# A delta-rule attention and two feed-forward stages on one core: transposition moved ahead of the state's change, a second bank for the first two Gram products, last places in two steps

### Which function is being tuned?

```python
# attention: q, k, v (4, 8, 768, 48), beta (4, 8, 768)
k_n = k / (norm(k) + 1e-6)
for t in range(S):
    y[:, :, t] = q_t @ state
    v_old = k_t @ state
    state += beta_t * outer(k_t, v_t - v_old)
# experts: x (3072, 384), E = 8, F = 1024
do_compute = x @ w_skip > 0
e_idx = argmax(x @ w_gate); gate_w = softmax(x @ w_gate)[e_idx]
x[do_compute] += gate_w * (relu(x @ w1[e]) @ w2[e])     # e = e_idx of the row
# last layer: d_ff = 2048
h = relu(x @ w_in); out = (h * h) @ w_out
```

### What does the change do?

- In step i, the transposition of the second half of piece i+2 is issued ahead of the change of the state (32 small products) and not behind it.
- For pieces 0 and 1 the second half of the Gram products and of the transposition use the bank `mb` in place of `gA`, so that they no longer wait for the first half's copies. VectorE drains both halves of piece 1 one behind the other, and a sum of squares is put behind them.
- Steps -1 and 0 issue 12 and 8 turns in place of 20 each. Step 23 has three new turns into `gA` ahead of the logits.
- GpSimd places the fifth batch of tokens with two indirect DMAs in step 22 and two in step 23, where it was four in step 22. Its subtraction for `w_lo` is put behind the placement and, in step 24, behind the issue of the indirect load of rows.
- The exponentials of the gates, and the VectorE work on them, are moved from step 23 to step 24.

```diff
+        def gram_bank(j, half):
+            return mb if j < 2 and half == 1 else gA
...
 # GpSimd
-                if post:
-                    part = slice((i - 1) * W_PART, i * W_PART)
-                    pool.wait_ge(w_hi_done, i)
-                    pool.tensor_tensor(w_lo[:, part], raw_w[:, n], w_hi[:, part].bitcast(F32),
-                                       ALU.subtract).then_inc(w_lo_done, 1)
                 if 6 <= i < PAIRS - 2:
                     place_tokens((i - 6) // 4, ((i - 6) % 4,))
-                elif i == PAIRS - 2:
-                    place_tokens(BATCHES - 2, range(B))
+                elif i in (PAIRS - 2, PAIRS - 1):
+                    place_tokens(BATCHES - 2, range(2) if i == PAIRS - 2 else range(2, B))
                 elif i == PAIRS:
...
+                if post:
+                    part = slice((i - 1) * W_PART, i * W_PART)
+                    pool.wait_ge(w_hi_done, i)
+                    pool.tensor_tensor(w_lo[:, part], raw_w[:, n], w_hi[:, part].bitcast(F32),
+                                       ALU.subtract).then_inc(w_lo_done, 1)
...
 # ScalarE: transposed(half) reads gram_bank(i + 2, half)
-                if i == PAIRS - 1:
+                if i == PAIRS:
                     exponents(0)
...
 # VectorE: gram_drain(half) reads gram_bank(j, half)
                     gains(1)
-                    squared_sums(4)
...
                 if gram:
                     gram_drain(0)
+                if o == 0:
+                    gram_drain(1)
+                    squared_sums(4)
...
-                if gram:
+                if gram and o != 0:
                     gram_drain(1)
...
-                if i == PAIRS - 1:
+                if i == PAIRS:
                     gates_last(0)
...
 # TensorE, in gram_of(1) and transposes(1), which write gram_bank(j, half)
-                    else:
+                    elif j >= 2:
                         pe.wait_ge(ba_done[0], j + 1)
...
-                    else:
+                    elif j >= 2:
                         pe.wait_ge(tin_ready[0], j + 1)
...
-                def first_turns(n):
+                def first_turns(n, m):
                     if i in (-1, 0):
-                        turns_beside(n)
+                        turns_beside(m if i == 0 else n)
...
 # the five calls of a step: (4) each before; (3, 0), (0, 2), (3, 0), (3, 3), (3, 3) after
...
+                if i == PAIRS - 1:
+                    turns_in(gA[:], 3)
                 if lg:
                     logits()
...
+                if gram:
+                    transposes(1)
                 if post and i <= PAIRS - 2:
                     state_change()
-                if gram:
-                    transposes(1)
```

More of the change, by code:

```diff
@@ L476, in transposed @@
                     act.wait_ge(tr_full[half], i + 3)
-                    copy(act, T[:, (i + 2) % TS, halves[half]].rearrange("p h t -> p (h t)"), gA[:], tin_ready[half])
+                    copy(act, T[:, (i + 2) % TS, halves[half]].rearrange("p h t -> p (h t)"), gram_bank(i + 2, half)[:],
+                         tin_ready[half])
                 if o % 4 == 2 and o < PAIRS - 2:
@@ L729, in gram_drain @@
                         last = dve.scalar_tensor_tensor(
-                            out=BA[:, j % BAB, h], in0=gA[:, P * k:P * (k + 1)],
+                            out=BA[:, j % BAB, h], in0=gram_bank(j, half)[:, P * k:P * (k + 1)],
                             scalar=gain[:, at:at + 1], in1=cst[:, C_UP:C_UP + P], op0=ALU.mult, op1=ALU.mult)
@@ L922, in gram_of @@
                         of = kq[of_state(b), j % KQB, h]
-                        last = pe.matmul(gA[quadrant(b), P * (h % G):P * (h % G + 1)], of[:, 0:CH], of, start=True, stop=True)
+                        last = pe.matmul(gram_bank(j, half)[quadrant(b), P * (h % G):P * (h % G + 1)], of[:, 0:CH], of, start=True, stop=True)
                     last.then_inc(g_full[half], 1)
@@ L935, in transposes @@
                         pe.wait_ge(ba_done[1], j + 1)
-                    else:
+                    elif j >= 2:
                         pe.wait_ge(tin_ready[0], j + 1)
                     for k, h in enumerate(range(H)[halves[half]]):
-                        last = pe.matmul(gA[:, P * k:P * (k + 1)], TT[:, j % TTS, h], ident_h[:], start=True, stop=True)
+                        last = pe.matmul(gram_bank(j, half)[:, P * k:P * (k + 1)], TT[:, j % TTS, h], ident_h[:],
+                                         start=True, stop=True)
                     last.then_inc(tr_full[half], 1)
@@ L1026, in logits @@
                     last.then_inc(lg_full, 1)
-                def first_turns(n):
+                def first_turns(n, m):
                     if i in (-1, 0):
-                        turns_beside(n)
+                        turns_beside(m if i == 0 else n)
                 if ahead:
                     level_x(o, 0)
-                first_turns(4)
+                first_turns(3, 0)
                 if inverse:
@@ L1049, in body @@
                     level_tu(o, 0)
-                first_turns(4)
+                first_turns(0, 2)
                 if i == PAIRS:
@@ L1068, in body @@
                     level_tu(o, 1)
-                first_turns(4)
+                first_turns(3, 3)
+                if i == PAIRS - 1:
+                    turns_in(gA[:], 3)
                 if lg:
```

### What did one profiled run look like?

The page is one execution under the profiler, slowest core; times in us unless marked ns, Lnnn a source line. Parts: engine busy times, 40 slices in busy tenths (PEclk is TensorE's granted clock), DMA queues, the critical chain, the costliest instruction groups (busy, mean ns, idle before and its releaser), DMA issues.

```text
span 931.9 us, 27494 instructions
## 1 busy us (share of the span) xinstructions
PE 886.8 (95%) x11686; PEld 691.1 (74%) x11687; DVE 540.5 (58%) x1073; ACT 453.4 (49%) x815; POOL 335.5 (36%) x312
## 2 busy tenths in 40 slices
PE   8899999899899998999999999999999999999998
PEld 4689888888889886899999888955555555555554
DVE  4676767767677563356456577887354454444333
ACT  5566666666666663344554443464333333333332
POOL 4656666666667644545655600110010010000000
PEclk9999999999999997999999999999999999999999
DMA  9144334543523422155646540020020010200200
GB/s 276 36 123 123 110 116 123 160 134 104 170 83 106 118 60 49 31 207 186 246 174 223 192 150 1 1 69 1 1 68 1 16 53 1 69 1 1 68 1 34
DMA packets 39936, 85.78 MB, mean 92 GB/s; under 512 B 9774, under 2 KB 30300, under 8 KB 37520
## 3 DMA queue, kind: packets, MB, share of 16 engines
q1 hardware_dynamic: 36752, 78.81, 26.8%
q0 software_dynamic: 3072, 5.32, 1.7%
HBM read 67.68 MB, written 18.21 MB: 92 GB/s over the span
## 4 chain that ended last, share of the span: by engine, by line
PE 54%; DVE 3%; ACT 1%; issue 1%; DVEq 0%
PE acc L1887 19%; PE h L1866 19%; PE h L1772 7%; PE acc L1786 6%; PE h L1793 1%; PE t L1846 1%; DVE w_in_rest_a L1644 1%; DVE sqr L1726 0%; DVE w_lo L1541 0%; PE t L1759 0%; DVE w_in_lo_a L1651 0%; ACT w_out_hi_a L1465 0%; DVE hl L1731 0%; ACT w_hi L1408 0%; DVE xl L1594 0%
## 5 line engine op out<-in xcount | busy, mean ns | idle before, releaser
L1726 DVE SCALAR_TENSOR_TENSOR sqr<-h,relu 128x512 f32<-128x512 f32 x96 | 66.3, 691 | 121.5 <-ACT relu L1486 121.1
L1486 ACT ACTIVATE relu<-h 128x512 f32<-128x512 f32 x96 | 57.3, 597 | 151.4 <-PE h L1866 151.2
L1392 POOL TENSOR_TENSOR rows_in<-rows_in,row_scale 128x1536 f32<-128x1536 f32 x5 | 13.7, 2748 | 266.5 <-DVE row_scale L1627 266.5
L1731 DVE TENSOR_TENSOR hl<-sqr,hh 128x512 f16<-128x512 f32 (+1 forms) x96 | 70.4, 734 | 51.8 <-ACT hh L1488 51.8
L1488 ACT ACTIVATE hh<-sqr 128x512 f16<-128x512 f32 (+1 forms) x96 | 60.5, 630 | 81.5 <-DVE sqr L1726 81.5
L392 POOL TENSOR_TENSOR Br<-BA,cst 128x512 f16<-128x512 f32 x48 | 66.2, 1380 | 41.5 <-DVE BA L729 41.4
L427 ACT ACTIVATE TT<-t 128x512 f16<-128x512 f32 x120 | 71.4, 595 | 1.6 <-PE t L901 1.5
L1408 ACT ACTIVATE w_hi<-raw 128x1024 fp32r<-128x1024 f32 x54 | 54.9, 1053 | 24.1 <-DMA raw<-wts 21.8
L729 DVE SCALAR_TENSOR_TENSOR BA<-gA,gain,cst 128x128 f32<-128x128 f32 x192 | 53.8, 342 | 14.5 <-PE gA L923 14.4
L399 POOL TENSOR_TENSOR TT<-Br,near 128x512 f16<-128x512 f16 x48 | 55.6, 1157 | 3.8
L923 PE MATMUL gA<-kq 48*64 48x128 f32 x768 | 52.8, 277 | 3.8 <-DVE BA L729 2.3
(11 more groups left out here) (231 smaller groups left out, 2488.2 us busy)
## 6 DMA issues: line engine op xcount, KB each, us to landing
raw<-wts SPq DMA_DIRECT2D x18, 1536.0 KB, 6.8
kq<-kqT SPq DMA_DIRECT2D x24, 448.0 KB, 4.0
R<-kv SPq DMA_DIRECT2D x24, 384.0 KB, 4.1
x_rows<-xs SPq DMA_DIRECT2D x48, 192.0 KB, 3.4
rows_in<-x_rows SPq DMA_DIRECT2D x8, 768.0 KB, 5.1
kn<-k_rows SPq DMA_DIRECT2D x24, 192.0 KB, 2.7
out<-rows_out SPq DMA_DIRECT2D x24, 192.0 KB, 1.9
raw_w<-first_w SPq DMA_DIRECT2D x24, 128.0 KB, 3.2
```

The costliest lines, as they stand in the source:

```text
L1486: act.activation(relu[:, f % 2], hb[f % 2][:], ACT.Relu, scale=HIDDEN if t else 1.0).then_inc(m_relu, 1)
L1726: dve.scalar_tensor_tensor(out=sqr[:, f % 2], in0=hb[f % 2][:], scalar=0.0, in1=relu[:, f % 2], op0=ALU.max, op1=ALU.mult).then_inc(m_sqr, 1)
L1731: dve.tensor_tensor(lo, sqr[:, f % 2], hi, ALU.subtract).then_inc(m_lo, 1)
```

### How fast was the old version?

| | |
|---|---|
| median of 3 runs | 933.53 us |
| the profiled execution | 933.7 us, span 931.9 us |
| TensorE busy | 886.8 us, 95% |
| VectorE busy | 540.5 us, 58% |
| ScalarE busy | 453.4 us, 49% |
| GpSimd busy | 335.5 us, 36% |

### What happened to the run time?

The edit saved 2.4% of the run time.

The changed kernel takes 909.38 us (median of 4 runs, 908.22 to 910.50) against 932.25 us for the kernel before (median of 4 runs, 929.37 to 934.21). The ratio is 0.9757, with a 95% interval of 0.9724 to 0.9790: 2.4% faster. The profiled execution took 908.48 us, its span is 906.7 us, 25.2 us shorter than the span before.

What follows compares the result with a forecast made beforehand. The prediction took TensorE to set the pace of the repeating steps. Savings of 14.7 us there, 3.5 at the start and 5 at the end sum to 23.2 us: 933.5 - 23.2 = 910.3 us, range 904 to 917 us.

Steps and rivals of the forecast that it cites:

- The size per step: Repeating steps: TensorE's 0.78 us wait for ScalarE's copy nearly goes; 0.7 us less in each of 21 steps, 14.7 us.
- That the other engines follow: Repeating steps: the other engines, busy for 64% to 70%, were expected to follow a step shorter by 0.7 us.
- The start, 3.5 us: First steps: 20 of 40 turns go, near 0.25 us each; GpSimd's four passes limit the gain to 3.5 us, not 5.
- The last steps, 5 us: End: shorter waits for `Er` and the rows, a better granted clock, less up to 0.7 us for new turns; together 5 us.
- less than 2 us: End, 356 to 372 us: the granted clock of 0.72 should stay nearer to 1.00, worth less than 2 us.
- The experts' stage should only begin earlier: Experts' stage, behind the last steps: it was expected only to begin earlier; no gain or loss of its own was counted.
- The slower case, about 940 us: Some repeating steps: granted clock falls, 30 us more on top of a lost gain; slower by over 0.5% had chance 0.02.

### Why was the prediction right, and where it was off?

The forecast was 910.3 us with a range of 904 to 917, and 909.38 us was measured, against 932.25 us before. The main cause is the one it named. TensorE sets the pace of the repeating steps and stood idle for 0.78 us in each, until ScalarE had copied the second transposed half. With the 32 small products that change the state put between the transposition and its reader, that idle time is gone. The 20 steps from step 2 to step 22 took 281.18 us before and 266.35 after, 14.83 of the 25.20 us by which the span shrank. With this part of the change alone in the kernel before, all waits for the copy went, none came in their place, and each step was 0.68 us shorter. That kernel's median moved by 11 us only (ratio 0.9894, 0.9858 to 0.9930). Its median granted clock was 0.986 and that of the kernel before 0.989; a difference of 0.003 in 935 us is an estimate of 3 us, about what is missing.

**The size per step: right.** The forecast took 0.7 us for each of 21 steps, 14.7 us. The last part of a step, from the output's products to the first-level product, took 206.87 - 203.91 = 2.96 us before and 209.82 - 207.57 = 2.25 us after, 0.71 us less. Its first row before the change:

```profile
203.91 1.14 PE L976 MATMUL yb<-Z,BA 64*64 64x48 f32 x32
```

The output's products now hold TensorE for 208.64 - 207.57 = 1.07 us where it was 204.88 - 203.91 = 0.97; the other two groups take 1.18 us in place of 1.21. That makes the missing 0.07 us of 0.78. The 0.1 us stands where a group of products with 64 rows is now followed by one with 128 rows. The page "TensorEngine Tiling (Array Packing)" of the Trainium skill, section Key Properties, says that a change of the tiling mode drains TensorE; the trace agrees, with about 0.1 us for it. Of the 14.83 us some 14 are the order. Two other things moved as well: the idle time put down to issue was 2.0 us in place of 3.6, and the granted clock was 0.97 in 150 to 200 us, where the longest of these gaps (1.7 us) lies.

**That the other engines follow: right.** VectorE, ScalarE and GpSimd were busy for 64% to 70% of the repeating steps before, and TensorE waited for none of them after.

**The start, 3.5 us: near in size.** Twenty of 40 turns (matmuls of ones whose result nobody reads) of about 0.25 us each were dropped, and GpSimd's four passes over a piece were expected to keep the gain at 3.5 us. The first-level product of step 1 starts at 36.47 us in place of 39.84, 3.4 us earlier. Steps -1 and 0 give 3.2 us of it: 20.86 us in place of 24.08, where three other kernels with the start as it was had 24.07 to 24.09 us. Step -2 differs between executions of the same start: it ended at 15.76 us before, at 14.63 with the order alone, and at 15.61 in the changed kernel. GpSimd did become the limit, as argued: TensorE waits 0.47, 0.51 and 0.48 us for its results in steps -2, -1 and 0. The 0.78 us for the copy stay at the end of these three steps, which have no change of the state to put ahead of it. No run had this part alone. The changed kernel with one subtraction of GpSimd moved in the experts' stage took 23.32 us for steps -1 and 0, with 2.5 us of idle time put down to issue and a granted clock of 0.66 in 18 to 23 us, so the start's gain isn't the same in every execution.

**The last steps, 5 us: the waits right, the size too small.** GpSimd was expected to be ready earlier, and so TensorE to wait less and to keep its clock. The last steps gave 8.73 us, and 8.0 us in a kernel that had only this part. Waits of 2.23, 0.24 and 0.49 us behind GpSimd's late subtraction went, as did 1.80 us for the rows; an issue gap was 0.76 us shorter; three new turns take 0.64 us and one new wait 0.37 us. That makes about 4.5 us. The other 4 us are the low clock, the term that was put at "less than 2 us": before, the granted clock was 0.57 in 356 to 364 us, 0.89 up to 371.4 and 0.92 up to 383.57, all behind the idle time; after, it was 1.00 throughout. The mean of 0.72 over 16 us that had been read doesn't bear out "less than 2 us": TensorE was busy for 13.9 us of them, and 13.9 x 0.28 is 3.9 us. Splitting the placement was credited with the gain, too. Alone it gave a ratio of 0.9955 (0.9931 to 0.9978), with a wait of 1.30 us for the same operand one step later and 3.96 us for the rows in its trace. The whole of the last steps' changes, with GpSimd's subtraction for `w_lo` behind the placement, the exponentials a step later and the three turns, gave 0.9918 (0.9894 to 0.9942).

**"The experts' stage should only begin earlier": wrong.** It began 27.64 us earlier and took 2.44 us longer. TensorE waited 2.31 us at the second expert's first product. The crossing to the experts had become shorter for TensorE than for the chain of last placements, identifiers and gates behind which GpSimd gathers rows and then does its two subtractions: the gather began 2.2 us behind the experts' first product before (385.79 and 383.57 us) and 6.9 us behind it after (362.80 and 355.93 us). In the kernel before GpSimd did its subtractions from 392.11 to 396.90 us and VectorE its own from 397.75:

```profile
392.11 4.79 POOL L1325 TENSOR_TENSOR w_lo<-raw,w_hi 128x1024 fp32r<-128x1024 f32 x2
397.75 2.35 DVE L1541 TENSOR_TENSOR w_lo<-raw,w_hi 128x1024 fp32r<-128x1024 f32 x2
```

In the changed kernel they met. GpSimd after the change:

```profile
368.23 5.76 POOL L1335 TENSOR_TENSOR w_lo<-raw,w_hi 128x1024 fp32r<-128x1024 f32 x2
...
370.60 3.39 POOL L1335 TENSOR_TENSOR w_lo<-raw,w_hi 128x1024 fp32r<-128x1024 f32 x1
```

VectorE after the change:

```profile
370.13 4.94 DVE L1551 TENSOR_TENSOR w_lo<-raw,w_hi 128x1024 fp32r<-128x1024 f32 x2
...
371.65 3.43 DVE L1551 TENSOR_TENSOR w_lo<-raw,w_hi 128x1024 fp32r<-128x1024 f32 x1
...
375.00 1.01 DVE L1530 TENSOR_TENSOR xl<-t,xh 128x512 fp32r<-128x512 f32 x2
```

A subtraction of VectorE took 1.21 us alone and 3.43 us here; one of GpSimd took 2.41 us alone and 3.39 us here. `xl`, for which TensorE waits, stands behind them in VectorE's order. With the first of GpSimd's two subtractions moved into its idle time ahead of the gather, VectorE's pair took 3.93 us and the wait was 1.33 us. The page "SBUF — State Buffer" of the Trainium skill, section Summary: rules for kernel authors, says that when VectorE has two SBUF inputs while a GpSimd operation reads SBUF, the second one to issue fully blocks until the first finishes. The trace agrees: VectorE's 3.43 us began at 371.65, and GpSimd's operation ended at 370.60 + 3.39 = 373.99, 1.09 us before VectorE's end, which is nearly the 1.21 us of a subtraction alone.

The two misses, 3.7 us too little in the last steps and 2.4 us given back, partly cancel. That the total was closer than its terms is luck.

**The slower case, about 940 us: it did not come, and its sum doesn't hold.** Fewer turns and denser steps might have let the granted clock fall in the repeating steps; it was 0.99 there. About 940 us is 910.3 us and 30 us, with the gain kept; with the gain lost it would be 963.5 us.

What stays open: what the three new turns are worth, since the kernel without them was not run, and why the order alone had three runs at a lower clock. The ratios of the order alone and of the last steps alone multiply to 0.9813, so 0.6% or about 5 us of the 0.9757 is left for the start, whose trace shows 3.4 us; the intervals are wide enough for that. The changed kernel with the order put back wasn't run either.

### What carries over to other kernels?

When the engine that sets the pace waits in every step for a copy of its own last product, look in its order for independent work of about that length and put it between the two; the rows of the step say beforehand what it brings. Read an idle gap on TensorE together with the granted clock of the stretch behind it, cut into short stretches: here the low clock cost about as much again as the waits (some 4 us beside 4.5). When a stage is made shorter, lay the other engines' work behind it on a time line once more: two pairs of operations that lay 0.85 us apart before met afterwards.

### What did the runs show that was not expected?

- VectorE and GpSimd block each other with plain subtractions of two operands in SBUF. A pair on VectorE took 2.35 us alone and 3.93, 4.94 and 6.64 us beside GpSimd's, with waits of TensorE of 1.33, 2.31 and 4.04 us behind them.
- TensorE's idle time that nothing explains but issue comes in gaps of up to 2 us: 3.6 us of it in steps 2 to 21 before, 2.0 us after, 4.2 us with the order alone. Several of the gaps keep their place in TensorE's order and change their length. Ahead of the last 8 of step 22's 32 small products of state and queries stood 1.03 us before, 1.03 us in both kernels with parts of the last steps, and 1.98 us with the order alone. In the changed kernel, which issues 20 turns less ahead of it, a gap of 0.27 us stands 21 products later. The longest gap of steps 2 to 21 (1.34 us before, at 186.40 us, and 1.73 us after, at 176.76 us) also stands 21 products later. What causes them isn't shown. Behind the 1.98 us gap the granted clock was 0.72 for the stretch of 326 to 332 us.

```profile
341.44 0.43 PE L968 MATMUL yb<-St,kq 48*64 48x48 f32 x8 [1.03 <-issue]
```

After the change:

```profile
322.51 0.26 PE L902 MATMUL bX<-X,TT 128*128 128x64 f16 x3 [0.27 <-issue]
```

- One kernel's runs can differ by more than 1%: with the order alone, 917.08 us at a granted clock of 0.994 and 927.79 us at 0.985, while the changed kernel stayed within 908.22 to 910.50 us. Of the four runs with the order alone only the fastest was profiled, so the cause isn't known.
